# A reordered recurrence turn and lead-in, with the first splits of two feed-forward layers made in the part in front

**Trace summary.** One profiled execution on the slowest core, in us unless ns is written; L12 is line 12 of the kernel. 1 busy time (PEld: TensorE's weight loads), 2 busy tenths in 40 slices (PEclk: granted clock), 3 DMA queues, 4 the chain that ended last, 5 costly groups with the idle time before them and its releaser, 6 DMA issues. The chain is left out here.

```text
span 1122.5 us, 25047 instructions
## 1 busy us (share of the span) xinstructions
PE 1025.4 (91%) x10832; PEld 887.4 (79%) x10832; DVE 489.1 (44%) x652; ACT 349.1 (31%) x636; POOL 231.1 (21%) x375
## 2 busy tenths in 40 slices
PE   3454999999999997899999999999997999999997
PEld 2354888898899896788888888888885888888886
DVE  6664587675473223552324223332225542333432
ACT  1232455554355432433222222222223211111111
POOL 0194849485764600000000000000000000000000
PEclk9565599998599979899999999999998999999999
DMA  4370154554242215730000200000002100000000
GB/s 138 92 214 18 48 152 136 137 139 120 69 113 82 84 45 125 187 96 1 29 1 20 63 1 1 0 0 0 0 0 65 44 24 24 1 24 12 12 23 23
DMA packets 46382, 66.31 MB, mean 59 GB/s; under 512 B 19308, under 2 KB 36204, under 8 KB 45036
## 3 DMA queue, kind: packets, MB, share of 16 engines
q1 hardware_dynamic: 46284, 64.87, 20.8%
HBM read 56.99 MB, written 7.86 MB: 58 GB/s over the span
## 5 line engine op out<-in xcount | busy, mean ns | idle before, releaser
L322 POOL TENSOR_TENSOR inv_step<-inv 128x30 f32<-128x30 f32 (+9 forms) x180 | 117.8, 655 | 140.0 <-DVE inv L579 126.4
L1032 DVE TENSOR_TENSOR hid<-gate,gbank 128x512 f32<-128x512 f32 x72 | 49.5, 687 | 203.6 <-ACT gate L978 203.6
L763 PE MATMUL mbank<-x_hi,w_hi 128*128 128x512 f32 x324 | 127.5, 393 | 6.7 <-DVE w_lo L1217 6.7
L763 PE MATMUL mbank<-x_hi,w_lo 128*128 128x512 f32 x324 | 126.9, 392 | 0.0
L330 POOL TENSOR_TENSOR inv<-inv,inv_step 128x30 f32<-128x30 f32 (+9 forms) x180 | 111.4, 619 | 14.1
L978 ACT ACTIVATE gate<-gbank 128x512 f32<-128x512 f32 x72 | 43.1, 598 | 225.9 <-PE gbank L763 225.9
L442 PE MATMUL bank<-a_m,lent_w 104*128 104x128 f32 x384 | 66.2, 343 | 38.6 <-ACT a_m L630 19.1
L442 PEld LDWEIGHTS bank<-a_m,lent_w 104*128 104x128 f32 x384 | 60.9, 249 | 41.2 <-issue 35.1
L763 PE MATMUL gbank<-x_hi,g_hi 128*128 128x512 f32 x216 | 84.9, 393 | 9.0 <-DVE v_lo L1012 9.0
L1234 DVE TENSOR_TENSOR hid<-hid,mbank 128x512 f32<-128x512 f32 x72 | 49.4, 687 | 96.9 <-PE mbank L763 93.5
L763 PE MATMUL mbank<-x_lo,w_hi 128*128 128x512 f32 x216 | 85.2, 394 | 0.0
(11 more groups left out here) (117 smaller groups left out, 1931.4 us busy)
## 6 DMA issues: line engine op xcount, KB each, us to landing
lent_w<-kb_in SPq DMA_DIRECT2D x12, 832.0 KB
vu_rows<-v_in SPq DMA_DIRECT2D x12, 832.0 KB, 6.9
r_m<-r_in SPq DMA_DIRECT2D x24, 416.0 KB
lent_x<-w_in SPq DMA_DIRECT2D x12, 429.8 KB
a_t<-a_in SPq DMA_DIRECT2D x12, 416.0 KB
x<-y_t SPq DMA_DIRECT2D x96, 40.0 KB
out<-o_sb SPq DMA_DIRECT2D x6, 640.0 KB, 3.2
lent_w<-moe_w SPq DMA_DIRECT2D x18, 128.0 KB, 2.3
```

The lines of the kernel that those rows point to most:

```text
L322: product = nc.gpsimd.tensor_tensor(part, column, row, op=ALU.mult)
L763: last = mm(out, w, x, start=n == 0, stop=n == len(seq) - 1)
L1032: nc.vector.tensor_tensor(hid[:, m % 2, :], gate[:, m % 2, :], p_val[m % 2][:, :], op=ALU.mult).then_inc(hid_done, 1)
```

**Starting point.**

- time, median of 3 (lowest to highest): 1128.83 us (1124.12 to 1130.77)
- the profiled execution: time, span: 1124.26 us, 1122.5 us
- TensorE busy, share of the span: 1025.4 us, 91%
- VectorE busy: 489.1 us, 44%
- ScalarE busy: 349.1 us, 31%
- GpSimd busy: 231.1 us, 21%
- recurrence, from the start to TensorE's last matmul in it: about 444 us
- gated layer, first to last matmul: 452.8 to about 847.5 us
- maximum layer, from its first matmul to the end: 854.3 to 1122.5 us

**Reference program.**

```
for t in range(S):                       # per batch and head, state is D x D, D = 40
    y[t] = r[t] @ state
    Sa = state @ a[t]
    state = state * w[t][None, :] - outer(Sa, b[t]) + outer(v[t], k[t])
x = y as (tokens, 320)
x = (sigmoid(x @ w_gate) * (x @ w_val)) @ w_out          # 320 -> 1536 -> 320
out = max(max(x @ w1, x @ w2), x @ w3) @ w_out2          # 320 -> 768 -> 320
```

**Modification.**

- The recurrence's TURN has a new order. TensorE's groups stand together by the size of their tiles (32x32, 40x40, 128-row); the gram matrices of "ga" are those of pair k+4; the part of the output that comes from the state is a step of its own ("sr"); "inv" and "lab" stand near the front of the turn.
- The lead-in is one explicit list of (step, pair, half) in place of four shortened turns.
- GpSimd copies the coefficient blocks of the odd pairs from the third on (ScalarE did), and clears three tiles that VectorE cleared; VectorE clears the PSUM banks only ahead of the second scan.
- TensorE multiplies a tile of ones 34 times while it has nothing to do at the start, and 8 times within the lead-in. The results are overwritten.
- The first tokens and weights of the gated layer are loaded two turns before the recurrence's end and split there, the first ones of the maximum layer in the last block of the gated layer. The results lie in a tile "early", which the recurrence uses for its own tiles until then. The gated layer's second group of weights is split after its first tile. The wait for the stores of the recurrence's output moves from the recurrence's end into the gated layer's DMA queue.

```diff
-N_CONSTS = 5
-N_CLEAR = 9
-FIRST = -4
+N_CONSTS = 8
+N_CLEAR = 6
+FIRST = -1
...
 TURN = (
-    ("inv", 0), ("sa", 0), ("ga", 0), ("am", 1),
-    ("sa", 1), ("vt", 0), ("scan", 0),
-    ("t1", 0), ("ga", 1), ("vt", 1), ("scan", 1),
-    ("t1", 1), ("labc", 0),
-    ("low", 0), ("gr", 0), ("labc", 1), ("lab", 0),
-    ("low", 1), ("vt", 2), ("scale_a", 0),
-    ("t2", 0), ("y", 0), ("vt", 3), ("sid", 0),
-    ("t2", 1), ("scale_kb", 0),
-    ("inc", 0), ("gr", 1), ("sid", 1), ("kb", 0),
-    ("inc", 1), ("am", 0), ("kb", 1), ("scale_kb", 1),
-    ("y", 1), ("v", 0), ("kb", 2), ("kb", 3), ("v", 1),
+    ("sa", 0), ("sa", 1), ("sid", 1), ("inv", 0), ("lab", 0),
+    ("vt", 0), ("vt", 1), ("kb", 0),
+    ("t1", 0), ("t1", 1), ("scan", 0), ("scan", 1), ("labc", 0), ("labc", 1),
+    ("gr", 0),
+    ("low", 0), ("low", 1),
+    ("vt", 2), ("vt", 3),
+    ("t2", 0), ("t2", 1), ("scale_a", 0),
+    ("kb", 1), ("kb", 2), ("am", 0),
+    ("sr", 0), ("sid", 0), ("scale_kb", 0), ("scale_kb", 1),
+    ("y", 0), ("inc", 0),
+    ("ga", 0), ("am", 1),
+    ("inc", 1),
+    ("kb", 3), ("gr", 1),
+    ("sr", 1), ("v", 0), ("v", 1),
+    ("y", 1),
+    ("ga", 1),
 )
 LEAD_IN = (
-    ("ga", 0), ("am", 1), ("ga", 1), ("labc", 0), ("labc", 1), ("lab", 0), ("scan", 0), ("kb", 0), ("kb", 1), ("scan", 1),
-    ("scale_a", 0), ("am", 0), ("kb", 2), ("kb", 3), ("scale_kb", 0), ("scale_kb", 1), ("v", 0), ("v", 1),
+    ("scan", 0, 0), ("scan", 0, 1), ("scale_a", 0, 0), ("am", 0, 0), ("scale_kb", 0, 0), ("scale_kb", 0, 1),
+    ("scan", 1, 0), ("ga", 0, 0), ("am", 0, 1), ("scan", 1, 1), ("ga", 0, 1), ("scale_a", 1, 0), ("am", 1, 0),
+    ("labc", 0, 0), ("labc", 0, 1), ("scale_kb", 1, 0), ("scale_kb", 1, 1),
+    ("ga", 1, 0), ("am", 1, 1), ("ga", 1, 1), ("labc", 1, 0), ("labc", 1, 1), ("lab", 0, 0),
+    ("scan", 2, 0), ("kb", 0, 0), ("kb", 0, 1), ("scan", 2, 1), ("kb", 0, 2), ("kb", 0, 3),
+    ("scale_a", 2, 0), ("am", 2, 0), ("scale_kb", 2, 0), ("scale_kb", 2, 1),
+    ("ga", 2, 0), ("am", 2, 1), ("ga", 2, 1), ("labc", 2, 0), ("labc", 2, 1),
+    ("scan", 3, 0), ("kb", 1, 0), ("kb", 1, 1), ("scan", 3, 1), ("kb", 1, 2), ("kb", 1, 3),
+    ("scale_a", 3, 0), ("am", 3, 0), ("scale_kb", 3, 0), ("scale_kb", 3, 1),
+    ("ga", 3, 0), ("am", 3, 1), ("ga", 3, 1), ("kb", 2, 0), ("kb", 2, 1), ("kb", 2, 2), ("kb", 2, 3),
+    ("v", 0, 0), ("v", 0, 1),
 )
-PAIR_OF = {"sa": 0, "t1": 0, "low": 0, "t2": 0, "inc": 0, "sid": 0, "vt": -1, "gr": -1, "y": -1, "v": 1,
-           "ga": 3, "kb": 3, "labc": 3, "scan": 4, "scale_a": 4, "scale_kb": 4}
+PAIR_OF = {"sa": 0, "t1": 0, "low": 0, "t2": 0, "inc": 0, "sid": 0, "vt": -1, "gr": -1, "sr": -1, "y": -1, "v": 1,
+           "kb": 3, "labc": 3, "ga": 4, "am": 4, "scan": 4, "scale_a": 4, "scale_kb": 4}
...
-    for name, x in (TURN if turn >= 0 else LEAD_IN):
+    if turn < 0:
+        yield from ((name, k, x) for name, k, x in LEAD_IN)
+        return
+    for name, x in TURN:
...
+        lent = gated.early
...
+        a_m = part(EH, GS, 2, PT)
+        tail = part(EH, 2, LINE)
+        inv_at = part(EH, 2, LINE)
+        inv = part(128, C, C)
+        lab_rows = part(128, 2 * SLOTS, C)
+        inv_step = part(128, C * C // 4)
...
+        y_t = gated.x_raw[1][0:EH, :, :].rearrange("e k t -> e (k t)")[:, 0:SLOTS * PT].rearrange(
+            "e (s t) -> e s t", s=SLOTS)
...
+                if 1 <= k and k + 2 < PAIRS:
+                    load_v(k + 2)
+                if k + 5 < PAIRS:
...
-            for k in range(PAIRS):
+            for k in range(PAIRS + 1):
+                if k == PAIRS - 2:
+                    sp.wait_ge(scan_done, 4 * PAIRS)
+                    sp.wait_ge(tr_done, TR_USE["kb", PAIRS - 1, 3] + 1)
+                    sp.wait_ge(pg_done, PG_USE["ga", PAIRS - 1, 1] + 1)
+                    for g in range(2):
+                        sp.wait_ge(st_y[g], 64 * 2)
+                    gated.load_x(sp, 0)
+                    gated.load_weights(sp, 0)
                 turn(k)
-            sp.wait_ge(scan_done, 4 * PAIRS)
-            sp.wait_ge(tr_done, TR_USE["kb", PAIRS - 1, 3] + 1)
-            for g in range(2):
-                sp.wait_ge(st_y[g], 64 * (PAIRS - 1))
-            gated.load_x(sp, 0)
-            gated.load_weights(sp, 0)
-            turn(PAIRS)
-            for g in range(2):
-                sp.wait_ge(st_y[g], 64 * PAIRS)
...
+            then(nc.gpsimd.memset(inv_at[:, :, :], 0.0))
+            then(nc.gpsimd.memset(a_m[:, :, :, :], 0.0))
+            then(nc.gpsimd.memset(s_t[:, :, :], 0.0))
...
+            def keep_odd_lab(k):
+                pool.wait_ge(pg_kept, kept_g("ga", k, 1))
+                for h in range(2):
+                    for c in range(2):
+                        at = 64 * h + C * c
+                        nc.gpsimd.tensor_copy(lab_rows[at:at + C, SLOTS:2 * SLOTS, :],
+                                              ak[at:at + C, k % 4, h, :, C * c:C * c + C]).then_inc(odd_kept, 1)
+
             for n in range(BLOCKS):
+                if n >= 1:
+                    keep_odd_lab(2 * n + 1)
...
-                pe.wait_ge(s_done, n)
+                pe.wait_ge(sum_done, n)
...
+                if k == 0 and q == 0:
+                    pe.wait_ge(cleared, N_CLEAR)
...
+            def state_outputs(k, g):
+                pe.wait_ge(y_kept, 2 * k + g)
+                pe.wait_ge(ld_r[g], 16 * k + 16)
+                pe.wait_ge(tr_kept, TR_USE["sid", k, g] + 1)
+                for s in group(g):
+                    for h in (1, 0):
+                        at = s % GS * PT
+                        last = mm(p_y[both(h), at:at + PT], s_rows[both(h), k % 2, s, :], r_m[both(h), s, h, :],
+                                  start=s % GS == 0, stop=True, skip_group_check=True)
+                last.then_inc(sr_done, 1)
+
...
                 if k > 0:
-                    pe.wait_ge(tr_kept, TR_USE["sid", k, g] + 1)
-                    for s in group(g):
-                        for h in (1, 0):
-                            at = s % GS * PT
-                            mm(p_y[both(h), at:at + PT], s_rows[both(h), k % 2, s, :], r_m[both(h), s, h, :],
-                               start=s % GS == 0, stop=True, skip_group_check=True)
+                    pe.wait_ge(sr_done, 2 * (k - 1) + g + 1)
...
+            def warm(count):
+                for _ in range(count):
+                    mm(p_b[1][:, :], hot[:, :], bc(hot[:, :], 1, 4), start=True, stop=True, skip_group_check=True)
+
             pe.wait_ge(consts, N_CONSTS)
-            pe.wait_ge(cleared, N_CLEAR)
+            pe.wait_ge(hot_set, 1)
+            warm(34)
             for t in TURNS:
                 for name, k, x in steps(t):
+                    if name == "ga" and k == 1 and x == 0:
+                        warm(8)
...
+                nc.vector.memset(hot[:, :], 1.0).then_inc(hot_set, 1)
                 nc.vector.memset(one_at[:, :], 0.0).then_inc(cleared, 1)
-                nc.vector.memset(inv_at[:, :, :], 0.0).then_inc(cleared, 1)
                 dve.wait_ge(cleared, 1)
                 nc.vector.memset(one_at[:, ::SEG], 1.0).then_inc(cleared, 1)
-                nc.vector.memset(s_t[:, :, :], 0.0).then_inc(cleared, 1)
-                nc.vector.memset(a_m[:, :, :, :], 0.0).then_inc(cleared, 1)
+
+            def clear_banks():
                 for b in (p_ds, p_y, p_tr[0], p_tr[1]):
                     nc.vector.memset(b[:, :], 0.0).then_inc(cleared, 1)
...
-                dve.wait_ge(lab_kept, 2 * n + 2)
+                dve.wait_ge(lab_kept, n + 2)
+                if n >= 1:
+                    dve.wait_ge(odd_kept, 4 * n)
...
+                    if name == "scan" and k == 1 and x == 0:
+                        clear_banks()
...
+                if t == PAIRS - 2:
+                    dve.wait_ge(pg_done, PG_USE["ga", PAIRS - 1, 1] + 1)
+                    gated.split_first(dve)
...
-                    elif name == "labc":
...
+                if t == PAIRS - 2:
+                    act.wait_ge(pg_done, PG_USE["ga", PAIRS - 1, 1] + 1)
+                    act.wait_ge(kbt_done, 2 * PAIRS)
+                    gated.first_hi(act)
...
+    def first_hi(self, act):
+
+        act.wait_ge(self.ld_in[0], 9 * 16)
+        self.nc.scalar.activation(self.first_w[0], self.raw_in[:, 0], ACT.Copy).then_inc(self.wt_hi, 1)
+
+    def split_first(self, dve, x):
+
+        layer_inputs(self.nc, dve, lambda: None, x, self.first_x_hi, self.first_x_lo, self.split, 0)
+
+    def first_lo(self, dve):
+
+        dve.wait_ge(self.wt_hi, 1)
+        self.nc.vector.tensor_tensor(self.first_w[1], self.raw_in[:, 0], self.first_w[0].bitcast(F32),
+                                     op=ALU.subtract).then_inc(self.wt_lo, 1)
...
+    def first_hi(self, act):
+
+        for j in range(2):
+            act.wait_ge(self.ld_wt[0][j], 48)
+            self.nc.scalar.activation(self.first_w[j], self.raw_in(0, j), ACT.Copy).then_inc(self.wt_hi, 1)
+
+    def split_first(self, dve):
+
```

(105 more changed lines are left out.)

81 lines of the change are left out of this document (36 added, 45 removed).

**Forecast.** The prediction took TensorE, busy for 91% of the span, to bound the kernel. Lead-in 13 + turns 18 + layer boundaries 8 and 5 made 44 us saved, so about 1085 us, range 1060 to 1108 us.

**After the run.** Run time went down by 3.6%.

| | before | after |
|---|---|---|
| time, median (lowest to highest) | 1126.47 us (1118.05 to 1130.77) | 1089.06 us (1078.11 to 1102.65) |
| ratio to before, 95% interval | | 0.9644, 0.9528 to 0.976 |
| profiled execution: time, span | 1124.26 us, 1122.5 us | 1078.11 us, 1076.6 us |

The ratio leaves out executions over 1.5% above the fastest of their kernel, here the one of 1102.65 us; the median has them in. A second set of four runs of the changed kernel gave 0.9681 (0.9609 to 0.9754), median 1084.45 us. The profiled execution was the fastest of its four, so its trace shows more than the typical gain of some 38 us.

The account below looks back on a forecast made before the run.

Parts of the forecast that it names:

- Layer boundaries: Ahead of the gated and maximum layers: TensorE idles 8.99 and 6.72 us for splits; early splits win about 8 and 5 us.
- Lead-in: Before the first solve: scan and scaling in VectorE's gaps and less clearing bring the first transpose about 13 us earlier.
- Turns: Recurrence: low clock after waits for the transposed inverse loses 24 us; "lab" earlier gives the solve room, winning 18.
- the two later falls of the clock: At 268 and 386 us, after waits for the transposed inverse: clock 0.55 for 38 us and 0.57 for 20 us.
- The two turns at 0.55 I leave: From 95 to 140 us: no gain counted, as TensorE will again wait for the first solve.
- Order alone wins little: Recurrence's turns: TensorE is already dense, 124.23 us busy in 128.00, so reordering by itself gains little.
- The way to a slower kernel: Front of every second turn: TensorE runs dry, five low-clock stretches of some 10 us, near 1145 us; slower given 0.04.

**Why the prediction was right: the sum held, one term was too large and one stretch was misjudged.**

The forecast was 1085 us, from four terms: 13 us in the lead-in, 18 us in the turns, 8 and 5 us at the two layer boundaries. The kernel measured 1089.06 us, and 1084.45 us in a second set of runs. The main cause of the gain is TensorE's clock in the recurrence's turns: with the old order of the turn put back alone, the kernel took 1104.52 us, so the order is worth 16 to 21 us of the 38 us gained, and the mean granted clock was 0.930 to 0.936 in place of 0.946 to 0.961. The rest is an earlier first solve (7.9 us) and early splits at the layer boundaries (11 us), both by the traces.

- **Layer boundaries, 8 and 5 us predicted.** The mechanism was right, the size a little too large: the waits of 8.99 and 6.72 us became 2.98 and 2.47 us, 6.0 and 4.25 us less, and the maximum layer gained another 0.9 us, as it worked 2.7 us at the low clock in place of 4.7 us. With the splits put back at the layers' start, the waits were 7.73 and 6.72 us and the trace was 11.4 us longer there.
- **Lead-in, 13 us predicted, 7.9 us measured.** The mechanism was right, the size was not. The prediction put GpSimd's first solve 13 us earlier, through work moved into VectorE's gaps and clearing taken from it, and counted 3 us for the clearing. But the scan now waits for its data: VectorE was idle for 3.52 us until the load landed, and began at 5.36 in place of 6.71 us, 1.35 us earlier. The clearing of the PSUM banks (2.11 us) only moved behind pair 0, still in the chain. VectorE's waits between its first scan and the transpose shrank from 18.8 to 10.1 us; one of 3.94 us for a gram matrix and one of 2.61 us for ScalarE's copy stayed, as the list has nothing for VectorE to do beside the last steps ahead of the transpose.
- **Turns, 18 us predicted.** Put back alone, the old order cost 16 to 21 us; by difference the turns gave some 19 us (38 - 7.9 - 11.1), and in three traces of the new order 26.8, 11.1 and 16.3 us. The size was met, the reason only in part. The prediction laid the two later falls of the clock to the wait for the transposed inverse, and priced the low stretches behind them. Its own trace has a wait that speaks against this as the whole reason:

```profile
214.18 0.76 PE L377 MATMUL bank<-b_sb,inv_rows 32*32 32x40 f32 x32 [1.39 <-DVE inv_rows L584]
```

  TensorE waited 1.39 us for the inverse here, in the kernel before, and the clock stayed at 1.00. The waits for the inverse are gone behind turn 0 in the changed kernel:

```profile
PE bank L444 <- issue: 3.7, 1, 3.7
PE bank L464 <- ACT kb_rows L703: 2.0, 3, 1.4
PE bank L455 <- DVE s_t L657: 1.8, 3, 0.6
PE bank L500 <- DVE ak L627: 1.8, 6, 0.3
PE bank L500 <- ACT vu_t L703: 1.5, 1, 1.5
...
PE bank L500 <- issue: 1.2, 1, 1.2
...
PE bank L424 <- issue: 1.0, 1, 1.0
...
PE bank L455 <- issue: 0.6, 1, 0.6
```

  (TensorE's waits from 92 to 409 us: the line that waited, for what, total us, times, longest; "issue" is a wait of which the profile shows no end by another engine. No line names inv_rows. L424 is the first triangular product; its one wait there ended at 260.95 us, when the inverse had been there for over 3 us.) When the waits were taken from the kernel before by a solve cut short, it gained 15 us and the low stretch at 272 us was gone, but another of 17 us came at 370 us behind a wait of 0.57 us. In the changed kernel the clock still fell twice, after waits of 1.26 and 1.35 us that do not name the inverse, and was back some 4 us later each time. A second trace of it had later stretches of 3.5, 20.5, 3.5 and 10 us, so that the turns' sum came out so near is in part luck.
- **"The two turns at 0.55 I leave": missed.** The prediction held that turn 0 would run at the lower clock as before. It begins so, but the clock came back at 109 us, 18 us after the first triangular product, and not at 135 us, 36 us after it. A low stretch of 14 in place of 36 us would be worth half the difference, 11 us, if TensorE were as dense; but it was busy for only 9.69 of the 14 us, and turns 0 and 1 took 53.0 in place of 58.7 us (52.2 and 53.0 us in two more traces of the new order). So some 6 us came from the stretch that the prediction left out, and from the later turns, where it priced the falls at 18 us, came 21, 5 and 11 us, 12 in the mean: two terms missed in opposite directions, and the sum held. It is the turn's order that shortens the stretch, not the new lead-in: with the old order put back alone the first product came at 91.92 us, but the clock was low until 128 us but for some 4 us, and the two turns took 62.4 us (in its longest execution, 1120.56 us).
- **"Order alone wins little": right at equal clock, not in time.** The prediction said so because the turns are dense. TensorE was busy for 295.48 us of the changed turns and for 332.65 us of those before. Multiplied by their mean clocks of 0.97 and 0.87 that is 287 and 289 us of work at full speed, the same within the clock's rounding. Idle time rose from 12 to 22.5 us. What the order won came by way of the clock, and that is about half of the kernel's gain. Turns at full clock take 28.0 us in both (157.63 to 241.51 us is three before; 117.51 to 287.42 us is six after, less 1.7 us for a low stretch of 3.4 us). Tile sizes side by side save TensorE 12 us of busy time against a mixed order of the same steps, yet the mixed order, timed beside the changed kernel, cost only 5 us (1089.17 against 1084.45 us), and their intervals overlap.
- **The way to a slower kernel did not come.** It had TensorE run dry at GpSimd's copies and the transposes at the front of every second turn, for five low stretches of some 10 us and a time near 1145 us. That time does not follow from the prediction's own terms: 50 us lost in place of 24, with the other gains of 26 us, gives about 1129 us. VectorE waited for GpSimd's copies for under 1 us each time, and TensorE had other groups ahead of it.

The Trainium skill, "TensorE: Matmul & The Clock Gate", section "What's actually happening", says that the default state is throttled and that activity releases it. The runs agree so far: in the lead-in and the turns of all eight traces of this case TensorE was at work up to every rise of the clock, and 14 wide multiplications put ahead of turn 0 in the kernel before raised it from 0.50 to 1.00 at 104.5 us.

What stays open: which part of the new order brings the clock back sooner. It isn't the sizes side by side, since mixing them kept the mean clock at 0.951 to 0.962 and the clock was back at 107 us. It isn't the higher clock at the start of turn 0 alone, since with the 14 multiplications it was up at 104.5 us and fell again at 111.5 us, for 27 us. Nor is it known what decides how long a later low stretch lasts. Other parts of the order (gram matrices one pair further ahead, the output step divided, the transposes nearer the front of the turn) were not tried one by one.

**What to carry to other kernels.**

Where TensorE is dense and yet the granted clock is below 1.00, price the low stretches before the idle time: here idle time of TensorE rose by 10 us in the turns and the kernel was still faster, as the clock was up. Look for the short waits of TensorE ahead of each fall (0.57 to 1.89 us where the clock fell in the turns named above), and judge an order by several runs, since the length of the low stretches differs from run to run. At a boundary between layers, make the first tile's preparation in the stage in front; its worth is the part of the wait in the timeline that the preparation fills (4.75 and 4.25 us here) plus a little for the clock (1.1 and 1.4 us), and it can be read off before it is built.

**What the runs showed of the hardware.**

- The clock can stay at 1.2 GHz while TensorE shows hardly any idle time: for 17 us from 370 us on in the kernel with the shorter solve (busy 17.00 of 17.00 us), and for 41 us from 148 us on with the old order in the changed kernel (busy 40.77 of 41.00 us, clock 0.51).
- A fall followed waits as short as 0.57 us, while waits of 1.35 and 1.41 us elsewhere (126.71 and 156.54 us of the changed kernel) and one of 2.12 us (156.07 us of its second trace) were followed by none.
- Two groups of the same small matmuls with another size between them cost about 0.14 us more than the two side by side.
